# GpSimd adds batch 0's raw values by fours in place of TensorE, and three pieces of the prelude change places

## What was changed

TensorE's `sum_values`, ScalarE's copy of its sums and the matrix of ones go. GpSimd's `pool_values` now takes batch 0 too, between its sums of unit 1's and of unit 2's queries, from raw values loaded in two pieces. `q_buf1` moves to the region of x. TensorE takes unit 0's local values ahead of unit 1's pooled turn. Unit 2's queries are loaded ahead of the values, and spread half by ScalarE and half by VectorE in the prelude, where ScalarE spread both halves later. Two of ScalarE's weight splits move up by one place.

```diff
@@ tensors
-        v_tok = tensor("v_tok", [P, V_TILES, HP * P], F32, slot_at[6])
-        q_buf1 = tensor("q_buf1", q_shape, F32, slot_at[6] + vt_bytes)
+        v_raw0 = [tensor(f"v_raw0_{c}", [PKEYS[c], FACTOR, HP * P], F32, slot_at[6] + vp_bytes * c) for c in range(2)]
+        q_buf1 = tensor("q_buf1", q_shape, F32, x_at)
@@ loads
             load_third(2)
-            e.dma_start(v_tok[:, :, :], vtok_d).then_inc(ld_vtok, 16)
+            for c in range(2):
+                e.dma_start(v_raw0[c][:, :, :], vpool_d[0, PKEYS[0] * c:PKEYS[0] * c + PKEYS[c]]).then_inc(ld_vraw0[c], 16)
+            load_q(2).then_inc(ld_q2, 16)
             load_v(0).then_inc(ld_v, 16)
             load_v(1).then_inc(ld_v1, 16)
-            load_q(2).then_inc(ld_q2, 16)
...
-            e.wait_ge(v_summed, 2)
-            e.wait_ge(scored, 2)
+            e.wait_ge(v_pool0, 2)
             load_chunk(6)
@@ tensor_program
-            def sum_values():
-
-                e.wait_ge(ld_const, 16)
-                e.wait_ge(ld_vtok, 16)
-                for j in range(V_TILES):
-                    c, row = divmod(POOL_ROWS * j, PKEYS[0])
-                    mm = e.matmul(banks[row:row + POOL_ROWS, V_BANKS[c], :], sum4, v_tok[:, j, :], start=True, stop=True,
-                                  skip_group_check=True)
-                    if row + POOL_ROWS >= PKEYS[c]:
-                        mm.then_inc(v_summed, 1)
...
             pooled_turn(0)
-            sum_values()
 
             e.wait_ge(at_copied, 1)
             turn(1)
-            pooled_turn(1)
             e.wait_ge(ld_v, 16)
             e.wait_ge(atp_copied, 1)
             values(0)
+            pooled_turn(1)
             pooled_values(0)
@@ scalar_program
-            spread_queries(0)
+            spread_queries(0, (0,))
             spread_queries(1)
             exps(0)
             pooled_exps(0)
             exps(1)
             copy_turned(0)
+
+            spread_queries(2, (0,))
             pooled_exps(1)
             copy_pooled_turned(0)
-            copy_pooled_v()
             copy_turned(1)
+            split_high((0, 0))
             copy_pooled_turned(1)
-            split_high((0, 0))
+            split_high((0, 1))
             copy_up(0)
-            split_high((0, 1))
             copy_up(1)
             for b in range(MLP_TILES[0][1]):
                 x_high(b)
             split_high((1, 0))
-            spread_queries(2)
             split_high((1, 1))
@@ vector_program
             pooled_normalise(1)
+
+            e.wait_ge(ld_q2, 16)
+            e.wait_ge(scored, 1)
+            e.tensor_copy(q_buf[64:128, :, 1, :], q_in2[64:128].rearrange("p h (g s) -> p (h g) s", s=QS)).then_inc(q_spread, 1)
             sum_up(0)
@@ gpsimd_program
-            def pool_values(c):
-                sum_of_four([v_raw[c][:, t, :] for t in range(FACTOR)], v_pool[0:PKEYS[c], c, :], pooled_v1)
+            def pool_values(batch, c):
+
+                if batch == 0:
+                    e.wait_ge(zero_keys, 3)
+                    e.wait_ge(ld_vraw0[c], 16)
+                raw = (v_raw, v_raw0)[batch == 0][c]
+                sum_of_four([raw[:, t, :] for t in range(FACTOR)], v_pool[0:PKEYS[c], c, :], pooled_v1 if batch else v_pool0)
...
             pool_queries(1)
+            pool_values(0, 0)
+            pool_values(0, 1)
             pool_queries(2)
             for block in PRELUDE_SPLITS[:2]:
                 split_low(block)
```

More of the change, by code:

```diff
@@ L40 @@
 PKEYS = (96, 48)
-POOL_ROWS = P // FACTOR
-V_TILES = -(-SEQ // P)
-CONST_AT = (0, 2, 2 + P, 2 + P + 3 * SKEYS, 2 + P + 3 * SKEYS + POOL_ROWS)
+CONST_AT = (0, 2, 2 + P, 2 + P + 3 * SKEYS)
 CONSTS = CONST_AT[-1]
@@ L80 @@
 BANKS = {0: (0, 1, 4, 0, 0), 1: (2, 3, 4, 2, 6)}
-V_BANKS = (6, 7)
 POOLED_OUT1, OUT1 = 5, 2
@@ L171, in bcast_last, with build @@
     return ap.unsqueeze(len(ap.shape)).broadcast_to(list(ap.shape) + [n])
-def build(nc, q_d, k_d, vwin_d, vtok_d, vpool_d, const_d, win_d, wout_d, probs_d, w1_d, w2_d, out_d):
+def build(nc, q_d, k_d, vwin_d, vpool_d, const_d, win_d, wout_d, probs_d, w1_d, w2_d, out_d):
     ctx = ExitStack()
@@ L184, in build @@
         ld_q, ld_q1, ld_q2, ld_v, ld_v1 = (semaphore(n) for n in ("ld_q", "ld_q1", "ld_q2", "ld_v", "ld_v1"))
-        ld_vtok, ld_vraw1 = (semaphore(n) for n in ("ld_vtok", "ld_vraw1"))
+        ld_vraw1 = semaphore("ld_vraw1")
+        ld_vraw0 = [semaphore(f"ld_vraw0_{c}") for c in range(2)]
         ld_w = [semaphore(f"ld_w{i}") for i in range(SLOTS)]
@@ L191, in build @@
         zero_keys = semaphore("zero_keys")
-        bf16_done, v_summed, v_pool0 = semaphore("bf16_done"), semaphore("v_summed"), semaphore("v_pool0")
+        bf16_done, v_pool0 = semaphore("bf16_done"), semaphore("v_pool0")
         q_spread, q_spread0 = semaphore("q_spread"), semaphore("q_spread0")
@@ L260, in build @@
         mask = consts[:, CONST_AT[2]:CONST_AT[3]].rearrange("p (a k) -> p a k", k=SKEYS)
-        sum4 = consts[:, CONST_AT[3]:CONST_AT[4]]
         probs = tensor("probs", [P, ROWS, EXPERTS], F32)
@@ L335, in build @@
         k_all = [tensor(f"k_all{b}", k_shape, F32, x_at + 8 * x_block_bytes) for b in range(BATCH)]
-        v_tok = tensor("v_tok", [P, V_TILES, HP * P], F32, slot_at[6])
         v_raw = [tensor(f"v_raw{c}", [PKEYS[c], FACTOR, HP * P], F32, x_at + 8 * x_block_bytes) for c in range(2)]
-        vt_bytes = V_TILES * HP * P * f4
         vp_bytes = FACTOR * HP * P * f4
-        q_buf1 = tensor("q_buf1", q_shape, F32, slot_at[6] + vt_bytes)
+        assert 2 * vp_bytes <= 2 * chunk_bytes
+        v_raw0 = [tensor(f"v_raw0_{c}", [PKEYS[c], FACTOR, HP * P], F32, slot_at[6] + vp_bytes * c) for c in range(2)]
+        q_buf1 = tensor("q_buf1", q_shape, F32, x_at)
         q_in1 = tensor("q_in1", [P, HP, UNIT], F32, x_at + 3 * x_block_bytes)
@@ L535, in sync_program @@
             e.wait_ge(pooled_k1, 1)
-            e.dma_start(v_raw[0][:, :, :], vpool_d[0:PKEYS[0]]).then_inc(ld_vraw1, 16)
+            e.dma_start(v_raw[0][:, :, :], vpool_d[1, 0:PKEYS[0]]).then_inc(ld_vraw1, 16)
             e.wait_ge(pooled_v1, 1)
-            e.dma_start(v_raw[1][:, :, :], vpool_d[PKEYS[0]:POOLED]).then_inc(ld_vraw1, 16)
+            e.dma_start(v_raw[1][:, :, :], vpool_d[1, PKEYS[0]:POOLED]).then_inc(ld_vraw1, 16)
             load_values(3)
@@ L899, in split_high, with spread_queries @@
                 e.activation(w_hi[i][:, fb, :], w_raw[i][:, fb, :], ACT.Copy).then_inc(w_hi_done, 1)
-            def spread_queries(unit):
+            def spread_queries(unit, halves=(0, 1)):
                 if unit in (1, 2):
@@ L910, in spread_queries @@
                     e.wait_ge(scored, 1 if unit == 2 else unit)
-                for par in range(2 if unit else 1):
+                for par in halves:
                     rows = slice(64 * par, 64 * par + 64)
@@ L944, in copy_pooled_turned @@
                 copy.then_inc(atp_copied, 1)
[L946 to L950, removed]
             def copy_up(unit):
@@ L1527, in gpsimd_program @@
                     e.wait_ge(pooled_out, UNITS_PER_BATCH)
-                    pool_values(0)
+                    pool_values(1, 0)
                 elif n == 10:
                     e.wait_ge(ld_vraw1, 32)
-                    pool_values(1)
+                    pool_values(1, 1)
             for tile in range(TILES - 1):
@@ L1589 @@
     w_in = w_in.reshape(F_BLOCKS // blocks, P, blocks, D_MODEL)
-    vtok = np.zeros((V_TILES * P, D_MODEL), v.dtype)
-    vtok[:SEQ] = vflat[0]
-    vtok = vtok.reshape(V_TILES, P, D_MODEL).transpose(1, 0, 2)
-    vp = vflat[1].reshape(POOLED, FACTOR, D_MODEL)
-    sum4 = np.repeat(np.eye(POOL_ROWS, dtype=np.float32), FACTOR, 0)
+    vp = vflat.reshape(B, POOLED, FACTOR, D_MODEL)
     columns = [np.broadcast_to(inputs[n].reshape(1, 1), (P, 1)) for n in ("moe_s", "moe_b")]
-    consts = np.concatenate(columns + [np.eye(P, dtype=np.float32), band_mask().reshape(P, -1), sum4], 1)
+    consts = np.concatenate(columns + [np.eye(P, dtype=np.float32), band_mask().reshape(P, -1)], 1)
     probs = inputs["moe2_domain_probs"].reshape(TILES, 2, HALF, EXPERTS).transpose(1, 0, 2, 3)
@@ L1602 @@
     arrays = {
-        "q": ql, "k": kl, "vwin": vw, "vtok": vtok, "vpool": vp,
+        "q": ql, "k": kl, "vwin": vw, "vpool": vp,
         "consts": consts,
```

## The program it belongs to

```python
def _attn_ref(q, k, v):                     # q, k, v: (2, 8, 576, 64)
    q_d = q.reshape(B, H, Sd, 4, D).mean(axis=3)     # pooled by fours, Sd = 144
    k_d = k.reshape(B, H, Sd, 4, D).mean(axis=3)
    v_d = v.reshape(B, H, Sd, 4, D).mean(axis=3)
    out_up = np.repeat(sm_attn(q_d, k_d, v_d), 4, axis=2)
    mask = np.abs(pos[:, None] - pos[None, :]) < 4   # the local part
    scores = np.where(mask, scale * np.matmul(q, k.transpose(0, 1, 3, 2)), -1000000000.0)
    ...
    return out_up + np.matmul(softmax(scores), v)
x = attn_out as (1152, 512)
x = (s * relu(x @ w_in) ** 2 + b) @ w_out            # d_ff 2048
out = sum over 4 experts e of p[:, e] * (relu(x @ w1[e]) @ w2[e])    # d_ff 1024
```

## The kernel as it stood

| | before |
|---|---|
| median of 3 runs | 631.24 us (630.74 to 631.59) |
| profiled execution | 631.96 us, span 629.8 us |
| TensorE matmul busy | 616.7 us (98%) |
| TensorE weight load busy | 573.4 us (91%) |
| VectorE, ScalarE, GpSimd busy | 280.4, 236.1, 243.4 us |
| share of TensorE in the chain that ended last | 96% |
| TensorE busy in 0 to 8, 8 to 16, 16 to 24, 24 to 32 us | 1.75, 6.02, 7.83, 6.75 us |
| TensorE busy in 32 to 40, 40 to 48, 48 to 56, 56 to 64 us | 8.00 us each |
| granted clock in each of these stretches | 1.00 |
| raw values for TensorE's sums: size, issue to landing | 1280 KB, 8.5 us |

### One profiled run, no edit

The page is one execution under the profiler, slowest core; times in us unless marked ns, Lnnn a source line. Parts: engine busy times, 40 slices in busy tenths (PEclk is TensorE's granted clock), DMA queues, the critical chain, the costliest instruction groups (busy, mean ns, idle before and its releaser), DMA issues.

```text
span 629.8 us, 11280 instructions
## 1 busy us (share of the span) xinstructions
PE 616.7 (98%) x4750; PEld 573.4 (91%) x4750; DVE 280.4 (45%) x477; ACT 236.1 (37%) x443; POOL 243.4 (39%) x210
## 2 busy tenths in 40 slices
PE   4999999999999999999999999999999999999997
PEld 3699999999999999999888999888999888999886
DVE  7565663534345233656332356332455332455332
ACT  4866553334334424444320344320344420344220
POOL 5584460010004315785720286620286610384000
PEclk9999999999999999999999999999999999999999
DMA  8395310110000014110000410100320100300111
GB/s 349 107 416 191 111 35 0 53 36 2 1 1 1 1 33 168 34 40 29 33 1 0 168 64 5 35 0 17 152 68 1 34 1 21 147 34 2 51 50 50
DMA packets 9314, 40.02 MB, mean 64 GB/s; under 512 B 1184, under 2 KB 1312, under 8 KB 7712
## 3 DMA queue, kind: packets, MB, share of 16 engines
q1 hardware_dynamic: 9120, 39.19, 17.4%
q10 hardware_dynamic: 144, 0.12, 0.1%
HBM read 36.95 MB, written 2.36 MB: 62 GB/s over the span
## 4 chain that ended last, share of the span: by engine, by line
PE 96%; DVE 2%; ACT 1%; DMA 1%; issue 0%; SPq 0%; ACTq 0%
PE banks L797 31%; PE banks L720 28%; PE banks L687 15%; PE banks L707 15%; PE banks L594 1%; PE banks L607 1%; PE banks L645 1%; PE banks L657 1%; DMA q_in<-q_dram 1%; PE banks L623 1%; PE banks L616 1%; ACT banks L925 0%; PE banks L679 0%; PE banks L590 0%; DVE a_pool L1175 0%
## 5 line engine op out<-in xcount | busy, mean ns | idle before, releaser
L720 PE MATMUL banks<-t_form,a_form 128*128 128x288 f32 x768 | 117.7, 295 | 0.0
L797 PE MATMUL banks<-w_hi,eg_hi 128*128 128x512 f32 x288 | 112.1, 389 | 0.0
L797 PE MATMUL banks<-w_hi,eg_lo 128*128 128x512 f32 x288 | 112.1, 389 | 0.0
L797 PE MATMUL banks<-w_lo,eg_hi 128*128 128x512 f32 x288 | 112.0, 389 | 0.0
L720 PEld LDWEIGHTS banks<-t_form,a_form 128*128 128x128 f32 x768 | 107.3, 188 | 0.0
L687 PE MATMUL banks<-x,w_hi 128*128 128x384 f32 x376 | 98.1, 342 | 0.2 <-DVE g_lo L1303 0.2
L720 PE MATMUL banks<-b_form,a_form 128*128 128x288 f32 x576 | 92.0, 295 | 0.0
L1032 ACT ACTIVATE eg_hi<-h 128x1024 fp32r<-128x1024 f32 x36 | 38.2, 1060 | 118.8 <-PE banks L797 118.8
L720 PEld LDWEIGHTS banks<-b_form,a_form 128*128 128x128 f32 x576 | 81.8, 188 | 0.2
L687 PEld LDWEIGHTS banks<-x,w_hi 128*128 128x128 f32 x376 | 67.3, 188 | 1.6 <-issue 0.9
L1301 DVE SCALAR_TENSOR_TENSOR banks<-g_full,consts,banks 128x384 f32<-128x384 f32 x48 | 29.9, 622 | 80.2 <-ACT g_full L1070 80.1
(11 more groups left out here) (115 smaller groups left out, 837.7 us busy)
## 6 DMA issues: line engine op xcount, KB each, us to landing
a_raw<-w_dram SPq DMA_DIRECT2D x16, 512.0 KB, 3.2
w_lo_full<-w_dram SPq DMA_DIRECT2D x4, 2048.0 KB, 8.6
v_buf<-vwin_dram SPq DMA_DIRECT2D x6, 512.0 KB, 7.8
w_raw<-w_in_dram SPq DMA_DIRECT2D x3, 1024.0 KB
w_raw<-w_out_dram SPq DMA_DIRECT2D x3, 1024.0 KB
q_in<-q_dram SPq DMA_DIRECT2D x6, 384.0 KB, 5.6
out_dram<-acc SPq DMA_DIRECT2D x6, 256.0 KB, 2.0
v_tok<-vtok_dram SPq DMA_DIRECT2D x1, 1280.0 KB, 8.5
```

The costliest lines, as they stand in the source:

```text
L720: mm = e.matmul(bank_of(u, which), w, m, start=start and k == 0 and j == 0, stop=k == KB // 2 - 1 and j == 2, skip_group_check=True)
L797: mm = e.matmul(bank, a[:, f, :], w[:, f, :], start=(f == 0 and j == 0), stop=(f == E_BLOCKS - 1 and j == 2))
```

## Measured

Slower: a run takes 0.72% more time than it did.

The changed kernel took 636.16 us (median of 6 runs, 634.62 to 638.33), against 631.6 us before (630.74 to 632.14). The ratio is 1.0072, with a 95% interval of 1.0059 to 1.0085: slower by 0.7%, some 4.6 us. The profiled execution is the quickest of the six, 634.62 us with a span of 632.4 us against 629.8.

What follows compares the result with a forecast made beforehand. TensorE, busy for 98% of the span, was taken to bound the kernel, so only its long stream's start could move. 631.24 - 0.25 (first product sooner) - 0.1 (ScalarE's freed time) gave 630.9 us, range 630.1 to 631.6.

Steps and rivals of the forecast that it cites:

- The first half should land near 10.5.: Prelude loads: first half of batch 0's raw values lands near 10.5 us; the raw values landed at 11.6 before.
- The sum: The whole forecast: 631.24 - 0.25 - 0.1 = 630.9 us, the 0.1 being freed time that ScalarE's order lets through.
- Six additions of 1.29 us, 7.8 us in a row: GpSimd in the prelude: its sums of raw values end between 18.4 and 20 us, before their use at 21.1.
- The turn up to 0.25 us sooner: TensorE's local turn of the second unit, at 18.61 us before, gains 0.25 us at most, as VectorE delivers its input late.
- unit 0's pooled values near 21.1: TensorE in the prelude: unit 0's pooled values start 0.4 to 0.5 us sooner, near 21.1 us.
- the first product 0.25 us sooner: End of the prelude: TensorE's first product, released by VectorE's sums of x, starts about 0.25 us earlier.
- The wait for unit 1's pooled weights: TensorE stands until 19.66 us; unit 0's local values (1.15 us) go into that wait, the pooled turn behind them.
- ScalarE's copy: Copy of unit 0's pooled output, at 22.71 us before, starts only near 22.45 behind a 0.62 us weight split.
- The strongest way to the other side: TensorE stands from 16.8 to 18.4 us, slowing roughly 5 us of attention work by half or more: 633.5 us; chance 0.07.

Runs made afterwards that it cites:

- the moves alone: Kernel before with unit 0's values, unit 2's queries and weight splits in their new places, TensorE still summing raw values: 631.4 us, ratio 1.0001.

## Looking back

### Why the prediction was wrong

**The outcome and its cause.** A time of 630.9 us was predicted (range 630.1 to 631.6), within 0.2% of before; it was 636.16 us, 0.7% slower. There are two causes of like size. The raw values of batch 0 were loaded to 96 and 48 partitions in place of 128: this took the DMA engines from 403 to 240 GB/s between 8 and 12 us, and from 410 to 149 between 12 and 15, and made keys that were issued ahead of these loads land at 12.08 us instead of before 8.97. With the loads padded to 128 partitions, and GpSimd's work unchanged, the loss fell from 4.6 to 2.4 us. The rest came from GpSimd's additions: with the wide loads and two of six additions left, the kernel took 630.98 us against 631.17 before. The narrow loads with two additions took 633.98 us against 631.68. So by the medians the loads cost 2.2 to 2.5 us and the additions 2.3 to 2.6 us, each known to a little over 1 us. The kernel of before with nothing changed but its one load cut at partition 96 lost 3.4 us (634.59 against 631.17).

**"The first half should land near 10.5."** This is the first step that failed: the new loads were priced at the rate of the old, by bytes alone. The first half was ready for GpSimd at 16.57 us. The sum put the effect of slower loads on others in flight at nothing, and this is what reached the end. With both loads on 128 partitions GpSimd could start at 11.26 us, near what had been said. The sign was in the trace of before, in batch 1's load to the same 96 partitions. Its stretches, 50 to 54 us, in the kernel before:

```profile
50.00:52.00 2.00, 2.00 (x16) 1.75 (x15) 0.69 (x1) 0.79 (x2) 1.14 (x1) 1.00 1.04 418
52.00:54.00 2.00, 2.00 (x97) 1.95 (x96) 0.72 (x2) 1.07 (x2) 0.14 (x1) 1.00 1.05 291
```

The DMA share stays above 1, the rate falls from 418 to 291 GB/s, and packets of 8192 B go from 309 to 577 ns. It cost nothing there, as nothing waited. The Trainium skill (SBUF — State Buffer, section "Door 1: The DMA port swizzle") says that a transfer's rate depends on how many of 16 SBUF ports its partitions reach, and that partitions 0 to 63 reach only eight. For 48 partitions half the rate is the estimate from this; the trace agrees in direction and shows a larger fall, 149 GB/s against 410 from 12 to 15 us. By its map 96 partitions reach all 16 ports, and the whole rate is the estimate from this; there the trace differs, with 250 GB/s in the kernel that was cut at 96, against 403, and the measurement decides.

**"Six additions of 1.29 us, 7.8 us in a row", done before they are needed.** This is the second step that failed. The price of an addition was right (1.25 to 1.27 us each), and the sums, though they ended at 24.43 us and not by 20, were there 0.87 us before their reader. The question was too small. It asked only whether the sums would be ready for their reader. It didn't ask whom GpSimd would hold meanwhile. VectorE's scalings of a few numbers, on the path, ended when GpSimd's running addition ended: 0.84 and 0.85 us in place of 0.17 and 0.28. With wide loads they took 0.92, 1.16 and 0.97 us, and with four additions left out 0.16, 0.17 and 0.23 us, where unit 1's turn started 1.84 us sooner. The Trainium skill (SBUF — State Buffer, section "Who interferes with whom") says that VectorE and GpSimd share a pair of SBUF ports under an exclusive lock held for a whole instruction, and that `tensor_scalar` can be one of those that need it; the ends that fall together, 20.55 beside 20.53 and 21.77 beside 21.74 us, agree. This too was to be read before the change: the same kind of scaling took 0.52 us at 18.23 us, beside one of GpSimd's additions, and 0.16 us at 14.37, with GpSimd idle.

**The turn up to 0.25 us sooner, unit 0's pooled values near 21.1, the first product 0.25 us sooner.** The sizes were right as far as the moves go. With the moves alone the local turn starts at 18.45 in place of 18.61 us, the pooled values at 21.13 in place of 21.52 and the first product at 26.02 in place of 26.24. Two readings on the way were off. The wait for unit 1's pooled weights, into which 1.15 us of work was put, was only 0.17 us long. And the chain that ended last runs ahead of the first product through TensorE's local values of unit 1, which end at 24.25 us before and at 24.03 with the moves alone, and not through ScalarE's copy. In the whole change this gain was buried. In the time the 0.22 us can't be seen: 631.4 us, ratio 1.0001 (0.9991 to 1.001).

**The strongest way to the other side, TensorE losing its faster rate without the sums, 633.5 us.** The mechanism exists, but not as it was put. Its ground was sound: the same six transposes took 1.54 us early and 0.88 us later before the change, and 1.54 us at 16.56 and 0.84 at 22.65 us after it. The clock column shows 1.00 at all four, but the trace's record of the clock begins only at 15.4 us before and at 18.1 us after the change, and the column counts the time ahead of it as 1.00. There the durations alone tell the rate. What didn't come is the loss of that rate. Taking the sums away leaves TensorE standing for 1.57 us where GpSimd doesn't hold VectorE up ahead of it (wide loads, two additions), and in that kernel's trace the clock stays at 1.00. With wide loads and all six additions TensorE waited 3.0 us for the held VectorE, and behind that wait the granted clock fell to 0.50, TensorE's lower level of 1.2 GHz, from about 21 to 24.4 us. Filling that wait with products that nobody reads kept it at 1.00 and gave 1.05 us back (632.56 against 633.61). So part of what the additions cost is paid through the clock, and of what narrow loads cost, too: the two kernels with narrow loads and unnamed gaps of 1.95 and 2.27 us had a granted clock of 0.50 from 18 to 20 us. The length of a wait alone doesn't tell: in the changed kernel's own profiled execution the clock stayed at 1.00 over a wait of 2.87 us. In four of the other five executions its mean over the kernel was 0.986 to 0.997, and the slowest of all, 638.33 us, had the 0.986; but the second slowest, 636.82 us, had 1.00. So the 1.5 us between the profiled execution and the median are at most in part this, and what else they are stays open.

**The range.** The range of 630.1 to 631.6 us was drawn around shifts of tenths on TensorE's and ScalarE's timelines. It had no term for the loads or for VectorE, which the change doesn't touch by name but whose inputs and ports it does.

### What to carry to other kernels

Price a load by its partitions as well as by its bytes: look in the trace for an earlier load of the same shape, and compare its packets with those of a full-width load of the same size. A slow load can also hold back what was issued ahead of it, so ask what else is in flight. When work moves to GpSimd, list VectorE's instructions beside it, the tiny ones first: each can wait until GpSimd's running instruction ends (up to 1.16 us for one of 0.17 here), and a chain of them can pay several times. If TensorE is left standing for a few microseconds as a result, look at the granted clock behind the wait.

### What the runs showed of the hardware

- Zeros are cheaper than a narrow load: with 0.9 MB of padding, loads to 128 partitions let the first pooled scores start at 10.02 us, against 13.20 us with the narrow ones.
- Narrow loads came out in different ways: in the trace of the changed kernel as keys that landed at 12.08 us; in those of two other kernels (the one before with its load cut at partition 96, and the changed one with two of its six additions) as gaps of 1.95 and 2.27 us on TensorE that have no named releaser. In all three a 16 KB packet of instructions started at 13.47 to 14.10 us, against 10.93 to 11.09 in the kernels with loads to 128 partitions. What these gaps are stays open.
- The clock's fall came late, behind the 3.0 us wait with wide loads and six additions: TensorE worked again from 20.02 us on, at 1.00 until 21, and was then at 0.5 for over 3 us although it had work throughout.
- Early in a trace the clock column can read 1.00 without a record behind it: before the change the record begins at 15.4 us, and six transposes that take 0.88 us at 18.61 took 1.54 us at 13.41.
